# One core of Trainium2: attention, a mixture of experts and a gated product in one kernel, with the work at its stage edges moved

## The chip, the core and the metric

The kernel runs on one core of a Trainium2 chip. A core has five engines with an instruction queue each: TensorE (PE, with PEld for its weight loads) multiplies matrices into PSUM banks, VectorE (DVE) and ScalarE (ACT) work elementwise, GpSimd (POOL) does the same more slowly and issues indirect DMAs, SyncE (SP) issues DMAs. The queues run in order and wait for one another by semaphores. The metric is the time of one execution on the device in microseconds (us), lower is better. TensorE's clock has two levels, 1.2 and 2.4 GHz; the profile tells which one was granted.

## What is computed

```python
scores = scale * np.matmul(q, k.transpose(0, 1, 3, 2))          # 4 batches, 8 heads, 576 tokens, 64 dims
mask = (rel >= 0) & (rel < 128)                                 # causal, window of 128
scores = np.where(mask, scores + bias[None], -1000000000.0)     # bias: a slope per head times distance
attn = np.exp(scores - max); attn = attn / (sum(attn) + 1e-09)
x = matmul(attn, v)                                             # as 2304 rows of 512
...
e_idx = np.argmax(x @ w_gate + modality_bias[modality_id], axis=1)   # one of 8 experts for each row
out[mask] = gate_w[mask, None] * (np.maximum(x[mask] @ w1[e], 0.0) @ w2[e])   # 512 -> 1024 -> 512
...
a = x @ w1; b = x @ w2                                          # 512 -> 1024
return ((a * b @ w3) @ w_out)                                   # w3 1024 x 1024, w_out 1024 x 512
```

All is float32. Large products are made of three, from a high part of each factor and the low part that is left: high x high, high x low, low x high (the function `three`).

## The kernel before

The kernel writes the queue of each engine by hand, and sets the order between them by semaphores. It has four stages.

**Attention** runs over 16 pairs of heads (`pair` on each engine; the first pair is written out, twelve are in a loop, three are written out again). For each of five query tiles of a pair PE makes the scores of two heads (line 1148), DVE adds the bias and takes the maximum (line 835), ACT makes the exponentials (line 615), PE transposes them (line 1139), and they are multiplied with v (lines 1180 to 1190). The end of a pair lies in the next one: DVE makes the reciprocals of the sums (`inverse_sums`, line 802), copies the product out (line 797), keeps the logits of the gate (`keep_logits`, lines 817 and 820) and normalises (`normalise`, line 811). POOL prepares the bias tables (`mask_bias`, two selections for each head, and `stage_bias`, line 443, a copy of two heads' tables) and copies the rows of x (`keep_rows`, line 489). SP loads q, k and v two pairs ahead, and each load waits until the buffer is free.

Beside the attention the kernel prepares w3 x w_out, a product that is needed in the last stage only. w3 comes in FC = 8 rows of 128 x 1024 (`load_late`, line 324), w_out in four pieces (`load_wout`). POOL splits them: `split_row_half` (lines 496 and 498) half a row of w3 in each of six pairs, for rows 0 to EARLY - 1 = 2; then `split_wout` (lines 502 and 505) one of eight parts of w_out in each of eight pairs, behind a wait for all four pieces; last `low_row` (line 510) for row 3. The rows share six buffers.

**Dispatch.** After the last pair DVE finds the expert of each token (lines 883 to 899), PE counts tokens with two products (lines 1261 and 1262), DVE works out the slot of each token (line 917, `slots_ready`), and POOL scatters x into expert order in DRAM with 20 indirect DMAs (line 534). Then SP loads the first tile of sorted x (line 392), and PE transposes it (`transpose_sx`, line 1278). Meanwhile PE multiplies the rows of w3 with w_out (`late_times_wout`, lines 1131 to 1133, 24 products for a row), ACT brings the results out of PSUM (`late_rows_out`, line 650), and DVE works out the tables that steer the expert steps: the counts (line 965, `experts_ready`), then tile, gate and side of each step (line 994, `tables_ready`). Between those stand DVE's low parts of rows 4 to 7 (`low_row`, line 922) and of the first expert's weights (`first_expert_low`, line 1000). ACT loads and splits the weights of the experts (lines 592 and 660).

**Expert steps.** There are 18 to 25 steps; each takes a tile of 128 sorted rows through one expert. How many there are is known only at run time, so the last ones stand behind branches: PE, DVE and SP read the count into a register, and steps beyond LIKELY = 20 stand in a body that is jumped over when there are none (line 1377 on PE). `no_steps` then raises the semaphores that the missing steps would have raised.

**Last stage.** The result y is transposed in tiles (`transpose_y_tile`, line 1270), split by ACT (line 739) and DVE (line 1099), and goes in six blocks through w1, w2 (lines 1393 to 1395) and w3 x w_out.

The line numbers here are those of the kernel before.

Of the kernel before, what the change touches and what calls it, by code (L numbers as in the profile page):

```python
# [5 lines left out]
ALU = mybir.AluOpType  # L6
ACT = mybir.ActivationFunctionType
# [7 lines left out]
P = 128  # L15
# [4 lines left out]
def attention_moe_kernel(nc, shape, q, k, v, modality, w_gate, mod_bias, w1, w2, m_w1, m_w2, m_w3, m_wout, out):  # L20
# [26 lines left out]
    EARLY = 3  # L47
# [81 lines left out]
    row_bufs = [R_EVEN + n * CH * 4 for n in (6, 7, 5, 2, 3)] + [o.at]  # L129
    neg_s = [o(f"neg_s{j}", [P, 2 * P]) for j in range(5)]  # L130
    bias = o("bias", [P, H * 2 * P])
    assert o.at >= row_bufs[-1] + 2 * F * 4
# [9 lines left out]
    assert o.at <= R_STAGE  # L142
# [6 lines left out]
    row_buf = (0, 1, 2, 3, 4, 0, 1, 5)  # L149
# [8 lines left out]
    r = Region(R_STEP)  # L158
# [49 lines left out]
    with ExitStack() as ctx:  # L208
# [3 lines left out]
        def sem(name):  # L212
# [7 lines left out]
        qk_ld = [sem(f"qk_ld{j}") for j in range(2)]  # L220
        v_ld = [sem(f"v_ld{j}") for j in range(2)]
# [10 lines left out]
            sem, ("chain", "centred", "exp_ready", "onehot_ready", "ranks_psum"))  # L232
        slots_ready, experts_ready, tables_ready, scattered, meta_ld, gates_ready, y_cleared = map(
# [74 lines left out]
        def _(sp):  # L308
# [14 lines left out]
            def load_late(g):  # L323
                sp.dma_start(row_landed[row_buf[g]], m_w3[g]).then_inc(late_ld[g], 16)

            load_qk(0, 0)
            load_v(0, 0)
            load_qk(1, 1)
# [34 lines left out]
            with sp.Fori((EARLY + 1 + WOUT_LOADS) // 2, PAIRS // 2 - 1) as it:  # L363
# [6 lines left out]
            load_late(EARLY)  # L370
            load_late(EARLY + 1)
# [6 lines left out]

            for g in range(EARLY + 2, FC - 1):
                sp.wait_ge(late_psum, g - EARLY - 1)  # L380
                load_late(g)
                store_late(g - EARLY - 2)
            for g in range(FC - EARLY - 3, FC - 2):
                store_late(g)
# [32 lines left out]
        def _(pool):  # L417
            pool.memset(ident, 0.0).then_inc(ident_zeroed, 1)
# [4 lines left out]
            pool.iota(rel, [[1, 2 * P]], base=-P, channel_multiplier=-1,  # L423
                      allow_small_or_imprecise_dtypes=True).then_inc(rel_ready, 1)
# [5 lines left out]

            def mask_bias(h):
                pool.wait_ge(bias_scaled, h + 1)
                tab = bias[:, h * 2 * P:(h + 1) * 2 * P]

                pool.affine_select(out=tab, in_=tab, compare_op=ALU.is_ge, fill=MASKED / scale, base=P,
                                   pattern=[[-1, 2 * P]], channel_multiplier=1).then_inc(bias_ready, 1)
                pool.wait_ge(bias_ready, 2 * h + 1)
                pool.affine_select(out=tab, in_=tab, compare_op=ALU.is_ge, fill=MASKED / scale, base=WINDOW - 1 - P,
                                   pattern=[[1, 2 * P]], channel_multiplier=-1).then_inc(bias_ready, 1)
# [18 lines left out]
            for pair in range(HP):  # L458
                mask_bias(2 * pair)
                mask_bias(2 * pair + 1)  # L460
                if pair < 2:
                    pool.wait_ge(bias_ready, 4 * pair + 4)
                    stage_bias(pair, pair)
                if pair == 0:
                    clear_buffers()
            pool.wait_ge(bias_ready, 2 * H)
# [24 lines left out]
            def split_row_half(g, n):  # L491
                part = slice(n * (F // 2), (n + 1) * (F // 2))
                hi, lo, landed = [t[row_buf[g]][:, part] for t in (row_hi, row_lo, row_landed)]
# [13 lines left out]
            def low_row(g):  # L507
                j = row_buf[g]
# [960 lines left out]
```

## Time and profile before

| | us |
|---|---|
| median of three runs | 746.46 |
| lowest and highest | 746.12, 747.12 |
| the profiled execution | 745.97 |
| its span, from the first to the last instruction | 744.2 |
| TensorE busy in it | 707.5 (95%) |
| VectorE busy | 303.3 (41%) |
| ScalarE busy | 195.8 (26%) |
| GpSimd busy | 207.7 (28%) |

Attention takes the stretch up to about 127 us, the dispatch up to about 182, the expert steps up to about 422, the last stage the rest. Times of rows are counted from the start of the span. An idle time in brackets at the end of a row is that of the engine just before it, with what ended it.

### The profile page before, as it was taken

To read this page: it belongs to the slowest core of one execution; us is meant where nothing else is said; L and a number is where in the kernel's file an instruction comes from. 1 tells how busy PE (TensorE), PEld (TensorE's weight loads), DVE (VectorE), ACT (ScalarE), POOL (GpSimd) and SP (SyncE) were. 2 spreads that over 40 slices of the span, in tenths; PEclk is the share of its full clock that TensorE was granted. 3 is DMA by queue.
4 is the path that set the end of the run, shared out by engine and by line. 5 is a ranking of instruction groups with operands and counts; after the bars stand their busy time and mean duration, and the time that the engine had idled before them with its cause. 6 is when DMAs were issued, how large, how long until landed. Compare 5 with 4: busy or idle time off the path is not lost.

```text
span 744.2 us, 14283 instructions
## 1 busy us (share of the span) xinstructions
PE 707.5 (95%) x4536; PEld 615.2 (83%) x4537; DVE 303.3 (41%) x815; ACT 195.8 (26%) x530; POOL 207.7 (28%) x222
## 2 busy tenths in 40 slices
PE   5999999996899999999999599999999999999995
PEld 4777777875788888888888499899899998998994
DVE  4888887960754545444444411211212112112111
ACT  5889896332120000000031132122021121121210
POOL 6353443585252000000044052122122122122221
PEclk9999999998999999999999889999999999999999
DMA  5466351597443010000025130100200101100001
GB/s 172 157 223 204 117 160 65 207 310 216 145 133 137 14 28 17 25 23 19 28 88 182 34 96 0 71 15 1 85 0 15 70 0 43 42 0 29 15 1 42
DMA packets 28742, 60.13 MB, mean 81 GB/s; under 512 B 7840, under 2 KB 7840, under 8 KB 28704
## 3 DMA queue, kind: packets, MB, share of 16 engines
q1 hardware_dynamic: 20448, 35.48, 14.9%
q10 hardware_dynamic: 5344, 14.68, 5.8%
q0 software_dynamic: 2912, 9.48, 3.3%
q8 instruction: 23, 0.38, 0.2%
q14 instruction: 15, 0.12, 0.1%
HBM read 44.12 MB, written 11.57 MB: 75 GB/s over the span
## 4 chain that ended last, share of the span: by engine, by line
PE 85%; ACT 4%; POOL 4%; issue 3%; DVE 2%; DMA 1%; DVEq 0%; SPq 0%; ACTq 0%; POOLq 0%
PE bank4and L1131 5%; PE bank4and L1133 5%; PE bank4and L1132 5%; PE bank0and L1393 5%; PE bank0and L1395 5%; PE bank0and L1394 5%; PE bank6and L1131 5%; PE bank6and L1133 5%; PE bank2and L1393 5%; PE bank6and L1132 5%; PE bank2and L1394 4%; PE bank2and L1395 4%; PE bank0and L1133 4%; PE bank0and L1132 4%; PE bank0and L1131 4%; PE bank6and L1180 3%
## 5 line engine op out<-in xcount | busy, mean ns | idle before, releaser
L539 POOL TENSOR_TENSOR wall<-stage,wall 128x2048 fp32r<-128x2048 f32 (+1 forms) x10 | 46.0, 4600 | 210.4 <-ACT wall L725 155.3
L1108 DVE TENSOR_TENSOR ab_sb<-a_sb,bank2and 128x384 f32<-128x384 f32 x48 | 26.6, 554 | 176.3 <-PE bank2and L1395 176.3
L562 POOL TENSOR_TENSOR abT_lo<-ab_sb,abT_hi 128x384 fp32r<-128x384 f32 x48 | 48.7, 1014 | 145.0 <-ACT abT_hi L750 145.0
L615 ACT ACTIVATE prob<-neg_s,neg_max 128x256 f32<-128x256 f32 (+2 forms) x160 | 74.2, 471 | 0.0
L746 ACT ACTIVATE a_sb<-bank0and 128x384 f32<-128x384 f32 x48 | 23.6, 492 | 176.2 <-PE bank0and L1395 176.2
L1393 PE MATMUL bank0and<-yT_hi,wall 128*128 128x384 f32 x192 | 65.1, 339 | 1.5 <-DVE yT_lo L1099 1.5
L1395 PE MATMUL bank0and<-yT_hi,wall 128*128 128x384 f32 x192 | 64.9, 338 | 0.0
L1394 PE MATMUL bank0and<-yT_lo,wall 128*128 128x384 f32 x192 | 64.9, 338 | 0.0
L1393 PE MATMUL bank2and<-yT_hi,wall 128*128 128x384 f32 x192 | 64.5, 336 | 0.0
L1394 PE MATMUL bank2and<-yT_lo,wall 128*128 128x384 f32 x192 | 64.4, 335 | 0.0
L1395 PE MATMUL bank2and<-yT_hi,wall 128*128 128x384 f32 x192 | 64.3, 335 | 0.0
L1131 PE MATMUL bank4and<-wall,hT_hi 128*128 x152 | 60.8, 400 | 2.4 <-DVE hT_lo L1036 1.7
L1131 PE MATMUL bank0and<-wall,sx_hi 128*128 x152 | 60.7, 400 | 0.6 <-DVE sx_lo L1022 0.6
L1133 PE MATMUL bank4and<-wall,hT_lo 128*128 x152 | 59.5, 392 | 0.0
L1133 PE MATMUL bank0and<-wall,sx_lo 128*128 x152 | 59.3, 390 | 0.0
L1132 PE MATMUL bank4and<-wall,hT_hi 128*128 x152 | 59.3, 390 | 0.0
L1132 PE MATMUL bank0and<-wall,sx_hi 128*128 x152 | 59.2, 390 | 0.0
L1131 PE MATMUL bank6and<-wall,abT_hi 128*128 128x512 f32 x144 | 57.6, 400 | 0.0
L1133 PE MATMUL bank6and<-wall,abT_lo 128*128 128x512 f32 x144 | 56.3, 391 | 0.0
L1132 PE MATMUL bank6and<-wall,abT_hi 128*128 128x512 f32 x144 | 56.1, 389 | 0.0
L725 ACT ACTIVATE wall<-stage 128x2048 fp32r<-128x2048 f32 x4 | 7.7, 1917 | 166.1 <-PE bank4and L1133 150.8
L1027 DVE TENSOR_SCALAR h_sb<-bank0and 128x512 f32<-128x512 f32 x40 | 25.7, 685 | 52.9 <-PE bank0and L1133 52.9
(222 smaller groups left out, 1442.2 us busy)
## 6 DMA issues: line engine op xcount, KB each, us to landing
stage<-in_moe_w ACTq DMA_DIRECT2D x12, 1024.0 KB, 5.1
x_cur<-x_sorted SPq DMA_DIRECT2D x28, 256.0 KB, 2.7
qT<-in_q SPq DMA_DIRECT2D x16, 320.0 KB, 3.0
kT<-in_k SPq DMA_DIRECT2D x16, 320.0 KB, 3.4
v_sb<-in_v SPq DMA_DIRECT2D x16, 320.0 KB, 4.3
row_landed<-in_moe_w SPq DMA_DIRECT2D x8, 512.0 KB, 4.2
y_cur<-y_sb SPq DMA_DIRECT2D x5, 768.0 KB, 3.6
wout_sb<-in_moe_w_out SPq DMA_DIRECT2D x4, 512.0 KB, 5.3
```

The lines of the kernel that those rows point to most:

```text
L539: return pool.tensor_tensor(wall[:, ds(lo_at, CH)], stage[j % 2], wall[:, ds(hi_at, CH)].bitcast(F32), ALU.subtract)
L562: pool.tensor_tensor(abT_lo[:, f, :], ab_sb[f % 2], abT_hi[:, f, :].bitcast(F32), ALU.subtract).then_inc(ab_lo_done, 1)
L615: act.activation(prob[u][0:rows, 0:nk], neg_s[u % 5][0:rows, 0:nk], ACT.Exp, scale=-1.0, bias=neg_max[0:rows, u:u + 1], accum_out=rowsum[j ...
L746: act.activation(a_sb[f % 2], bank[f % 2][:, 0:BN], ACT.Copy).then_inc(a_ready, 1)
L1027: ins = dve.tensor_scalar(h_sb[:, n * 512:(n + 1) * 512], bank[n], 0.0, None, ALU.max)
L1108: dve.tensor_tensor(ab_sb[f % 2], a_sb[f % 2], bank[2 + f % 2][:, 0:BN], ALU.mult).then_inc(ab_ready, 1)
L1131: pe.matmul(dst, hi, whi, start=begin, stop=False)
L1132: pe.matmul(dst, hi, wlo, start=False, stop=False)
L1133: return pe.matmul(dst, lo, whi, start=False, stop=end)
L1393: pe.matmul(dst, wall[:, at:at + P], yT_hi[:, kc, :], start=(kc == 0), stop=False)
L1394: pe.matmul(dst, wall[:, at:at + P], yT_lo[:, kc, :], start=False, stop=False)
L1395: ins = pe.matmul(dst, wall[:, at + LO:at + LO + P], yT_hi[:, kc, :], start=False, stop=(kc == KC - 1))
```

## The change

- **Start.** SP loads the first 256 columns of q and k of pair 0 first, then the rest; q and k of pair 1 are loaded by ACT. PE multiplies the table `rel` with itself into a bank that nobody reads, six times while it waits for the first load and twice within the first pair. ACT runs one Exp on a column of `rel`. POOL writes the masked bias tables of the first pair straight into their staging tile, clears the buffers behind that, and copies the tables back later. DVE's wait for the cleared buffers moves from ahead of the first pair to its end; PE's waits for the identity matrix and ACT's memsets move or go.
- **Attention.** EARLY is 5: POOL splits a whole row of w3 in each of five pairs, behind a new wait for the reciprocals of the pair, and then w_out in eight pairs behind the same wait. The pieces of w_out are loaded with the rows of w3. Each row has a buffer of its own, and row 3 is split within attention.
- **Dispatch.** The ranks products stand behind row 0. DVE's low parts of rows 5 to 7 stand together behind the counts. DVE's first two subtractions for the first expert wait for a new semaphore, `rows_sent`, which POOL raises behind its last indirect DMA. ACT takes row 2 out of PSUM before it waits for the counts, and loads the second matrix of the first expert only when the first tile of x has landed. One chunk of row 7 on PE moves into the first expert step.
- **End of the expert steps.** The condition is turned round on PE and DVE, so that the case without further steps stands first; on PE the transposes of the third tile of y stand within each of the two branches.

```diff
-    EARLY = 3
+    EARLY = 5
+    WARM = 6
...
             for p in range(2, EARLY + 1):
                 next_v(p, p % 2)
                 next_qk(p + 2, p % 2)
                 load_late(p - 1)
-            for n in range(WOUT_LOADS):
-                p = EARLY + 1 + n
-                next_v(p, p % 2)
-                next_qk(p + 2, p % 2)
-                load_wout(n)
+                load_wout(p - 2)
...
-            for p in range(1, 2 * EARLY + 1):
+            for p in range(1, EARLY + 1):
                 feed_pair(p // 2, p % 2)
-                split_row_half((p - 1) // 2, (p - 1) % 2)
+                pool.wait_ge(rinv_step, p * 2 + 2)
+                for n in range(2):
+                    split_row_half(p - 1, n)
                 keep_rows(p // 2, p % 2)
             pool.wait_ge(wout_ld, WOUT_LOADS * 16)
...
+            pool.memset(mid[:, 0, 0, 0:1], 0).then_inc(rows_sent, 1)
...
-            act.wait_ge(ident_ready, 1)
+            for dst, src in ((qT, q), (kT, k)):
+                act.dma_start(dst[1], src[1]).then_inc(qk_ld[1], 16)
+            act.wait_ge(rel_ready, 1)
+            act.activation(den[:, 0:1], rel[:, 0:1], ACT.Exp)
...
+            late_rows_out(FC - 2)
+            act.wait_ge(x_ld[0], 16)
             for j in range(2):
                 act.wait_ge(lo_done, j + 1)
                 load_chunk(expert_chunk(expert_of(0), j + 2), j, stage_ld)
-            late_rows_out(FC - 2)
...
             dve.sem_inc(normed, 1)
-            dve.wait_ge(cleared, 1)
             all_pairs(dve, pair)
...
-            low_row(EARLY + 2)
-            low_row(EARLY + 3)
+            for g in range(EARLY, FC):
+                low_row(g)
...
-            low_row(FC - 1)
             dve.wait_ge(pair_bias_ready, PAIRS + 2)
+            dve.wait_ge(rows_sent, 1)
             first_expert_low(range(2))
...
+            def warm_up(n):
+
+                for _ in range(n):
+                    pe.matmul(bank[7][:, 0:P], rel[:, 0:P], rel[:, 0:P], start=True, stop=True)
...
-            pe.wait_ge(qk_ld[0], QK_LOADS)
-            pe.wait_ge(pads_set, 5)
+            pe.wait_ge(rel_ready, 1)
+            warm_up(WARM)
+            pe.wait_ge(qk_first, QK_LOADS)
             scores(0, 0, 0)
...
-            with pe.If(steps > LIKELY):
+            with pe.If(steps < LIKELY + 1):
+                pe.wait_ge(sx_ready, LIKELY + 2)
+                pe.wait_ge(y_added, E + 2)
+                transpose_y_tile(2, y_sb, bank[4])
+                no_steps(ROUNDS - LIKELY)
+            with pe.Else():
                 with pe.Fori(LIKELY // 2, ROUNDS // 2) as it:
                     maybe_two_steps(it)
-            with pe.Else():
-                no_steps(ROUNDS - LIKELY)
+                pe.wait_ge(sx_ready, ROUNDS + 2)
+                transpose_y_tile(2, y_sb, bank[4])
```

On POOL, this stands between the row copies of two pairs of attention in the kernel before (`row_landed` is a landed row of w3, `row_hi` and `row_lo` its parts; the numbers tell buffers apart):

```order
L489 COPY x_sb<-xo_67 128x5x128
L443 COPY pair_bias_95<-bias 128x512
L496 CAST row_hi_118<-row_landed_120 128x512
L498 TENSOR_TENSOR row_lo_119<-row_landed_120,row_hi_118 128x512
L489 COPY x_sb<-xo_68 128x5x128
```

And in the changed kernel:

```order
L498 COPY x_sb<-xo_67 128x5x128
L450 COPY pair_bias_95<-bias 128x512
L505 CAST row_hi_118<-row_landed_120 128x512
L507 TENSOR_TENSOR row_lo_119<-row_landed_120,row_hi_118 128x512
L505 CAST row_hi_118<-row_landed_120 128x512
L507 TENSOR_TENSOR row_lo_119<-row_landed_120,row_hi_118 128x512
L498 COPY x_sb<-xo_68 128x5x128
```

The second half of the row has moved into the same pair.

On DVE, in the dispatch, these are the long subtractions behind the slots in the kernel before, with the short operations of the tables left out (`wall` holds the split weights of the experts; line 1000 is in a helper and printed only where its order is fixed):

```order
L917 CAST slot_idx<-slotf 128x20
L922 TENSOR_TENSOR row_lo_131<-row_landed_132,row_hi_130 128x1024
...
L965 CAST tab_count<-count_f 128x4
L922 TENSOR_TENSOR row_lo_119<-row_landed_120,row_hi_118 128x1024
L922 TENSOR_TENSOR row_lo_122<-row_landed_123,row_hi_121 128x1024
...
L994 TENSOR_SCALAR tab_side<-tab_side 128x28
L922 TENSOR_TENSOR row_lo_134<-row_landed_135,row_hi_133 128x1024
```

And in the changed kernel:

```order
L929 CAST slot_idx<-slotf 128x20
...
L976 CAST tab_count<-count_f 128x4
L934 TENSOR_TENSOR row_lo_134<-row_landed_135,row_hi_133 128x1024
L934 TENSOR_TENSOR row_lo_137<-row_landed_138,row_hi_136 128x1024
L934 TENSOR_TENSOR row_lo_140<-row_landed_141,row_hi_139 128x1024
...
L1005 TENSOR_SCALAR tab_side<-tab_side 128x28
L1011 TENSOR_TENSOR wall<-stage_143,wall 128x2048
```

Nothing long is left between the slots and the counts, three subtractions stand behind the counts, and the first expert's follows on the tables, behind its new wait.

On PE, this is the end of the expert steps in the kernel before, from the transposes of two tiles of y to the first product of the last stage; the body that is jumped over stands between the second and the third piece:

```order
L1270 MATMUL bank6and<-ident,y_sb 128x128 x8
L1377 COMPARE_AND_BRANCH
L1378 UNCONDITIONAL_BRANCH
...
L1378 COMPARE_AND_BRANCH
L1377 UNCONDITIONAL_BRANCH
L1380 UNCONDITIONAL_BRANCH
L1270 MATMUL bank4and<-ident,y_sb 128x128 x4
L1393 MATMUL bank0and<-yT_hi,wall 128x384
```

And in the changed kernel:

```order
L1290 MATMUL bank6and<-ident,y_sb 128x128 x8
L1399 COMPARE_AND_BRANCH
L1290 MATMUL bank4and<-ident,y_sb 128x128 x4
L1399 UNCONDITIONAL_BRANCH
L1405 UNCONDITIONAL_BRANCH
...
L1405 COMPARE_AND_BRANCH
L1290 MATMUL bank4and<-ident,y_sb 128x128 x4
L1404 UNCONDITIONAL_BRANCH
L1420 MATMUL bank0and<-yT_hi,wall 128x384
```

The transposes of the third tile now stand ahead of the jump over that body (line 1399, unconditional), to which only four transposes at its end are added.

## Rows read from the trace of the kernel before

**Rows 1.** A wait of PE: us in total, times, longest us.
```profile
PE bank4and L1270 <- issue: 3.7, 1, 3.7
```

**Rows 2.** Timeline of the start: start us, us, engine, line, operation.
```profile
4.77 0.80 PE L1148 MATMUL bank0and<-kT,qT 64*128 64x128 f32 x4 [4.77 <-DMA kT<-in_k]
...
7.05 0.29 DVE L835 CUSTOM_DVE_ANT_0 neg_s<-bank0and,pair_bias 128x128 f32<-128x128 f32 x1 [2.72 <-POOL zero L455]
...
7.45 1.28 ACT L615 ACT_TABLE_LOAD   x1 [7.31 <-DVE neg_max L835]
...
14.78 0.29 DVE L835 CUSTOM_DVE_ANT_0 neg_s<-bank4and,pair_bias 128x128 f32<-128x128 f32 x1 [2.03 <-POOL pair_bias L443]
```

**Rows 3.** Timeline of DVE: where the third and the fourth pair begin.
```profile
23.20 0.28 DVE L835 CUSTOM_DVE_ANT_0 neg_s<-bank0and,pair_bias 128x128 f32<-128x128 f32 x1
...
30.34 0.28 DVE L835 CUSTOM_DVE_ANT_0 neg_s<-bank4and,pair_bias 128x128 f32<-128x128 f32 x1
```

**Rows 4.** Timeline around 70 us: POOL's wait for w_out, and DVE.
```profile
69.62 0.69 DVE L797 COPY oT<-bank6and 128x512 f32<-128x512 f32 x1 [0.29 <-PE bank6and L1190]
...
70.40 0.62 POOL L443 COPY pair_bias<-bias 128x512 f32 x1 [3.36 <-DMA wout_sb<-in_moe_w_out]
...
71.77 1.28 POOL L505 TENSOR_TENSOR wout_lo<-wout_sb,wout_hi  x1 [0.19 <-POOL wout_hi L502]
...
72.46 0.64 DVE L820 TENSOR_TENSOR lgp<-lg_heads 128x40 f32 x1
...
77.17 0.69 DVE L797 COPY oT<-bank6and 128x512 f32<-128x512 f32 x1 [0.29 <-PE bank6and L1190]
```

**Rows 5.** Load of a row, line 820 behind it; landings of row loads up to 80 us.
```profile
28.64 1.53 SPq L324 DMA_DIRECT2D row_landed<-in_moe_w  x1
...
36.62 0.20 DVE L820 TENSOR_TENSOR lgp<-lg_heads 128x40 f32 x1
...
DMA to landing us min/median/max: 3.6/5.2/5.7
```

**Rows 6.** Timeline behind the last pair, DVE and POOL.
```profile
130.87 0.33 DVE L892 TENSOR_TENSOR onehot<-lg,top 128x160 f32<-128x160 f32 x1
...
131.62 2.44 POOL L510 TENSOR_TENSOR row_lo<-row_landed,row_hi 128x1024 fp32r<-128x1024 f32 x1 [6.50 <-ACT row_hi L637]
...
132.18 2.06 DVE L897 TENSOR_TENSOR onehot<-wt,top 128x160 f32<-128x160 f32 x1
```

**Rows 7.** The scatter: line 534 (ns min/median/max), its landings, and the timeline.
```profile
L534 POOL DMA_INDIRECT x_sorted<-x_sb,slot_idx x20: 910/971/2647, 139.5 to 168.6; - x20
...
DMA to landing us min/median/max: 2.9/6.0/9.2
...
158.01 2.29 DVE L1000 TENSOR_TENSOR wall<-stage,wall 128x2048 fp32r<-128x2048 f32 x1 [0.66 <-ACT wall L660]
...
158.50 2.65 POOL L534 DMA_INDIRECT x_sorted<-x_sb,slot_idx  x1 [0.30 <-issue]
...
168.65 0.91 POOL L534 DMA_INDIRECT x_sorted<-x_sb,slot_idx  x1 [0.30 <-issue]
...
174.52 7.78 POOL L548 MEMSET y_sb<- 128x9216 f32 x1 [4.96 <-DMA x_sorted<-x_sb,slot_idx]
```

**Rows 8.** PE behind its wait for x; busy times, granted clock (before last two), DMA.
```profile
178.30 1.12 PE L1278 MATMUL bank4and<-ident,x_cur 128*128 128x128 f32 x4 [5.79 <-DMA x_cur<-x_sorted]
...
174.50:181.30 6.80, 3.00 (x9) 2.57 (x10) 1.38 (x2) 1.09 (x1) 6.78 (x1) 0.50 0.67 164
```

**Rows 9.** Two branches of PE (ns), its first product of the last stage, granted clock.
```profile
L1377 PEldq COMPARE_BRANCH  x1: 4092/4092/4092, 421.2 to 421.2; - x1
...
L1351 PEldq COMPARE_BRANCH  x3: 68/220/307, 384.3 to 408.8; - x3
...
428.51 0.66 PE L1393 MATMUL bank0and<-yT_hi,wall 128*128 128x384 f32 x1 [1.50 <-DVE yT_lo L1099]
...
423.70:433.90 10.20, 6.47 (x21) 6.13 (x22) 1.98 (x3) 5.14 (x5) 4.38 (x1) 0.50 0.41 104
```

More of the change, by code:

```diff
@@ L369, in _ @@
             sp.wait_ge(pv_done, PAIRS * PVS)
-            load_late(EARLY)
-            load_late(EARLY + 1)
+            for g in range(EARLY, FC - 1):
+                load_late(g)
             sp.wait_ge(pair_bias_ready, PAIRS + 2)
@@ L377, in store_late @@
                 sp.dma_start(w34_rows[:, g, :], late_out[g % 2]).then_inc(late_st[g % 2], 16)
[L379 to L383, printed above, removed]
+            for g in range(FC - 2):
                 store_late(g)
@@ L456, in clear_buffers @@
                 pool.sem_inc(xo_free, 2)
[L458 to L461, printed above, removed]
+            clear_buffers()
+            for pair in range(1, HP):
+                for h in (2 * pair, 2 * pair + 1):
+                    mask_future(h)
+                for n in range(2):
+                    mask_far(2 * pair + n, table(2 * pair + n), 4 * pair + 1 + n)
+                if pair == 1:
                     pool.wait_ge(bias_ready, 4 * pair + 4)
[L463 to L466, printed above, removed]
+                    stage_bias(1, 1)
+            pool.tensor_copy(bias[:, 0:4 * P], pair_bias[0].rearrange("p h c -> p (h c)")).then_inc(bias_ready, 1)
+            pool.wait_ge(bias_ready, 2 * H + 1)
             pool.memset(ones, 1.0).then_inc(tri_ready, 1)
@@ L492, in split_row_half @@
                 part = slice(n * (F // 2), (n + 1) * (F // 2))
-                hi, lo, landed = [t[row_buf[g]][:, part] for t in (row_hi, row_lo, row_landed)]
+                hi, lo, landed = [t[g][:, part] for t in (row_hi, row_lo, row_landed)]
                 if n == 0:
@@ L519, in _ @@
             with pool.Fori(0, FC // 2) as it:
[L520 to L521 removed]
+                for j in range(2):
+                    half = it + (EARLY + 1) // 2
                     feed_pair(half, j)
[L523 removed]
+                    pool.wait_ge(rinv_step, half * 4 + (j * 2 + 2))
+                    split_wout(it * 2 + j)
                     keep_rows(half, j)
[L525 to L527 removed]
+            for j in range(2):
+                feed_pair(PAIRS // 2 - 1, j)
+                keep_rows(PAIRS // 2 - 1, j)
             pool.wait_ge(slots_ready, 1)
@@ L691, in _ @@
                 load_chunk(expert_chunk(expert_of(0), j), j, stage_ld)
-            for g in range(2, FC - 4):
+            for g in range(3, FC - 4):
                 late_rows_out(g)
@@ L854, in pair @@
                     normalise(p - 1, 1 - j)
+                else:
+                    dve.wait_ge(cleared, 1)
             def each(t, n=E):
@@ L1262, in _ @@
             pe.matmul(bank[1][:, 0:E * CB], ones, ohe, start=True, stop=True).then_inc(ranks_psum, 1)
-            late_times_wout(1, range(3, FC))
-            for g in range(2, FC - 1):
+            for g in range(1, FC - 1):
                 late_times_wout(g, range(FC))
@@ L1329, in step @@
             def step(s, j, half):
+                if isinstance(s, int) and s == 0:
+                    late_times_wout(FC - 1, range(FC - 1, FC))
                 transpose_h(s)
```

96 lines of the change are left out of this document (50 added, 46 removed).

## The prediction

> **What bounds the kernel now.** I read the page first: TensorE (PE) is busy 95% of the span, so the kernel can only get shorter where PE stands still, works at the low one of its two clock levels, or is held back by a slower partner. The table of PE's waits then says where: 5.8 us for the sorted rows of x [rows 8], 3.7 us put down to "issue" [rows 1]; the first keys cost 4.8 us at the start [rows 2]. None of these is in a long loop; all are at edges between stages, which is what the change touches. The reader should see in the timeline of the start [rows 2] that PE begins at 4.77, but VectorE (DVE) begins only at 7.05, released by a memset of GpSimd (POOL), and that the table load of ScalarE (ACT), 1.28 us, comes after DVE's first result. The first pairs are slow: the second one takes 23.20 - 14.78 = 8.42 us, the third 7.14 [rows 2, 3]. At the dispatch, the chain is DVE (rank of each token) -> POOL (20 indirect DMAs that scatter x) -> SyncE (load of tile 0) -> PE. At the end of the expert steps, one branch of PE's sequencer lasts 4.09 us [rows 9].
>
> **The start.** (a) The first bias tables are masked straight into their staging tile, and the wait for the cleared buffers moves behind the first pair, so DVE no longer waits for the memset that released it at 7.05 [rows 2]. It now needs PE's first scores. They come with the loads: 256 of 640 columns of q and k instead of all. Bounds: landing as before (PE at 4.77 and 0.6 us of scores, DVE at 5.4, -1.6) and an estimate of 4.0 for PE if less than half the bytes land 0.8 us sooner (DVE at 4.6, -2.5). (b) ACT's dummy Exp loads the table while nobody waits: -1.28, of the same chain [rows 2]. (c) The second pair takes 1.3 us too long though no wait of that size stands in it. I put that down to PE's low level, which a kernel that has just begun would have; eight dummy products and a denser start may raise it earlier. At most this gives back 8.42 - 7.14 = 1.3 us of the second pair, at least nothing. Sum -2.9 to -5.1; I take -3.8, with half of (c). What is late next: the weights of the gate, which SyncE loads only after the memset; PE waits for them in the first pair, and that is why I do not take the far end.
>
> **Attention.** (d) The four pieces of w_out are loaded with the rows of w3, two pairs apart from the end of the row splits, not one; POOL's wait of 3.36 us for the last piece goes [rows 4]. That wait pushed the split of w_out onto DVE's small addition of line 820, which took 0.64 instead of 0.20 us. The next oT copy came 77.17 - 69.62 = 7.55 us after the one before, against 7.14 normally [rows 3, 4]: such a delay goes through in full. Gain -0.4. (e) The price: POOL now splits a whole row of w3 in each of five pairs (two casts, as long as the copy of this size at 70.40, 0.62, and two subtractions of 1.28, as at 71.77, one behind the other: 3.9 us with the gaps [rows 4]), where it split half a row in each of six. SyncE issues the load of a row 7.98 us ahead of line 820 (28.64 and 36.62), and it lands 3.6 to 5.7 us after that, median 5.2 [rows 5]. Landing at 5.2, the second subtraction lies at 7.85 to 9.13 and holds line 820 for 1.15 us; landing at 5.7 only the second cast is in the way, 0.3; at 3.6 nothing. The mean is 0.5, and it is paid in four pairs, as row 0 is loaded long before: +2.0, bounds 0 and 4 x 1.28 = +5.1. The new wait for the reciprocals costs POOL nothing: it holds the splits and the row copy queued behind, and the next bias table has over 4 us of room.
>
> **Dispatch.** (f) POOL's split of row 3 after the last pair is gone. While it ran (2.44 us), DVE's line 897 took 2.06 us; its neighbour of the same size takes 0.33 [rows 6]. The ranks product stands right behind row 0 now; PE gets there at about the time the one-hots are ready, so it neither waits nor holds the chain. Everything up to the slots is earlier by 2.06 - 0.33 = 1.7. (g) POOL issues 20 indirect DMAs, 0.97 each in the median, and 0.30 between. The slow ones lie over DVE's long subtractions: the one at 158.50 took 2.65 and ended 0.8 us behind line 1000 [rows 7]. Issuing took 168.65 + 0.91 - 139.52 = 30.0 us; 20 x 0.97 + 19 x 0.30 = 25.1, so 4.9 is lost. In the new order the two subtractions of the first expert wait for the last issue, and of four row subtractions three remain, in one go. I let them cost 1.5: -3.4 (bounds: 2.5 lost, -2.4; 0.8 lost, -4.1). (h) The last scatter landed 174.52 - 168.65 = 5.9 us after its issue, while expert weights were loading; scatters take 2.9 to 9.2, median 6.0 [rows 7]. The next weights now wait for x: 0 to -3.0, I take -0.9. So x arrives at 178.3 - 6.0 = 172.3. PE has filler until about 170.4: its products end at 172.5, less the chunk of row 7 that moved behind (0.7), less a wait of about 1.4 near 151 for an eviction that ACT now does before it waits for the expert count. It stands still for 1.9 instead of 5.79 [rows 8]. (i) PE worked at the low level from 174.5 to 181.3 [rows 8]; its first transposes took 1.12. With the shorter wait the level may stay: 0 to -1.4, I take -0.7. Dispatch -6.7; bounds -4.0 (nothing from h and i, the low end of g) and -8.1, where PE has no gap left. The new waits: behind DVE's wait for the last issue stand the two subtractions, which PE needs some 5 us later; behind ACT's wait for x stand the second matrices of the first expert, needed about 18 us after x.
>
> **End of the expert steps.** (j) The branch order is swapped, and the transposes of the third y tile stand in the branch that is taken. The branch at line 1377 held PE's sequencer for 4.09 us; a nearer one, line 1351, 0.31 at most [rows 9]. But the order of instructions shows that the far jump is not removed: it stands behind the transposes now (line 1399), over the same body. So the transposes come at once (done about 422.7), then 0.6 for drain and counts, then 4.09: the products of the last stage begin at 427.3 instead of 428.51 [rows 9]. -1.2. The other end: the new jump costs as little as line 1351. Then the split of y by ACT and DVE is last, about 424.8 (-3.7), and the 2.2 us at the low clock from there to 433.9 go too: -5.9.
>
> The Trainium skill, Runtime: NRT & Kernel Launch, "Instruction fetch mechanics", says that a taken branch to a target outside the fetched window waits for the fetch. By that rule the new jump is as dear as the old, which is my -1.2; the swap as a cure would give the -5.9.
>
> **Sum.** -3.8 - 0.4 + 2.0 - 6.7 - 1.2 = -10.1 us. The profiled execution took 745.97 us, 0.5 below the median of 746.46, so 735.9 in its terms and **736.3** as a median.
>
> **Rivals.** *A, the far jump disappears.* For it: line 1351 is cheap. Against it: the body jumped over is as long as before. 4.7 more: 731.6. *B, the splits hold DVE for a whole subtraction in each of four pairs, or the scatter gives little.* For it: landing at 5.2 is the median, and the queue gets a w_out piece behind every row. 3.1 more from (e): 739.4; or the low end of the dispatch: 739.0. With half of the other, up to 741. *C, slower.* One mechanism: POOL's row splits hold DVE for all of their 3.9 us, not for the one small addition. Five pairs would cost 19 instead of 2 us, 753. It decides from 12.1 / 5 = 2.4 us a pair. For it: what hits line 820 goes through in full [rows 4]. Against it: only line 820 and the reciprocals of a pair read SBUF alone, and the half-row splits of before left the third pair at 7.14 [rows 3]. *D, the clock gives all.* (c) and (i) in full instead of by half: 0.65 + 0.7 more, 735.0. *E, the change doesn't do what it says at the scatter:* POOL's slow issues come from full DMA queues, not from DVE's subtractions, and stay as they are. (g) is nothing, x comes 3.4 later: 739.7. For it: the weights of the first expert load in the same stretch. Against it: the issue at 158.50 ends just behind line 1000, and most of the 20 take 0.97 [rows 7]. The Trainium skill, SBUF — State Buffer, "Who interferes with whom", speaks for E: a tensor_tensor of VectorE was not seen to stall the descriptors of GpSimd's DMAs, since it takes only the read side of the shared port.
>
> **Chances.** Forecast with its neighbours (D among them, 733.5 to 738.5) 0.60; A 0.12; B 0.17; E 0.08; C 0.03. The range holds all but the far ends of A and B: 730 to 741.5. A measurement here tells 0.2%, 1.5 us, from no change. Only C, or a sum of all low ends, is not faster by that: faster 0.95, same 0.02, slower 0.03.
>
> **What would show it.** Start: DVE's first op near 4.6 to 5.4, no table load between its result and the first Exp, second pair under 8 us. Attention: line 831 of the new kernel (was 820) over 0.6 us in up to four pairs, and those pairs over 7.14. Dispatch: issues of the scatter in 26 to 27.5 us, x at 172 less what the start gained, a PE wait for x of 1 to 3 us. End: a branch of about 4 us at line 1399 and PE's wait before the last stage still over 3 us. I am wrong if the pairs with row splits reach 9 us, or if the jump is short.

## The result, and the profile after

| us | before | after |
|---|---|---|
| median of four runs | 746.29 | **735.27** |
| lowest and highest | 745.62, 747.12 | 733.28, 736.98 |
| the profiled execution | 745.97 | 736.98 |
| its span | 744.2 | 735.2 |

The ratio is 0.984 (95% interval 0.981 to 0.987). The forecast was 736.3, in the range 730 to 741.5. The profiled execution of the changed kernel is the slowest of its four, so rows come from it and, where they vary, from further executions.

The waits of TensorE (PE) in the kernel after (engine, operation, what it waited for: us in total, times, longest):

```profile
PE bank0and L1420 <- issue: 4.3, 1, 4.3
PE bank2and L1153 <- ACT probT L619: 3.7, 9, 1.0
PE bank0and L1162 <- DMA kT<-in_k: 2.1, 2, 1.3
```

The wait for x of [rows 8] is not in this list; the one for the jump, 3.7 in [rows 1], now leads it, and has moved to the first product of the last stage. The timeline of the start:

```profile
1.72 1.28 ACT L610 ACT_TABLE_LOAD   x1 [1.58 <-PEq L1469]
...
5.04 0.80 PE L1162 MATMUL bank0and<-kT,qT 64*128 64x128 f32 x4 [0.83 <-DMA kT<-in_k]
...
6.09 0.29 DVE L846 CUSTOM_DVE_ANT_0 neg_s<-bank0and,pair_bias 128x128 f32<-128x128 f32 x1 [2.23 <-PE bank0and L1162]
...
8.72 1.22 PE L1162 MATMUL bank0and<-kT,qT 64*128 64x256 f32 x4 [1.30 <-DMA kT<-in_k]
...
14.79 0.29 DVE L846 CUSTOM_DVE_ANT_0 neg_s<-bank4and,pair_bias 128x128 f32<-128x128 f32 x1 [1.20 <-PE bank4and L1162]
...
22.25 0.28 DVE L846 CUSTOM_DVE_ANT_0 neg_s<-bank0and,pair_bias 128x128 f32<-128x128 f32 x1
```

Against [rows 2], the table load is hidden, and VectorE (DVE) begins 0.96 earlier. But PE's first scores are later (4.77 before), the third tile of scores waited 1.30 for the second part of k, and the second pair begins where it did (14.78 before). What the start gains lies in the second pair, which takes 22.25 - 14.79 = 7.46 us and not the 8.42 of [rows 2, 3]. The addition of the logits, held in pairs with row splits, in the timeline of DVE, and the same neighbour that took 2.06 in [rows 6]:

```profile
35.68 0.20 DVE L831 TENSOR_TENSOR lgp<-lg_heads 128x40 f32 x1
...
42.82 0.23 DVE L831 TENSOR_TENSOR lgp<-lg_heads 128x40 f32 x1
...
50.09 0.42 DVE L831 TENSOR_TENSOR lgp<-lg_heads 128x40 f32 x1
...
57.38 0.51 DVE L831 TENSOR_TENSOR lgp<-lg_heads 128x40 f32 x1
...
132.84 0.33 DVE L909 TENSOR_TENSOR onehot<-wt,top 128x160 f32<-128x160 f32 x1
```

The scatter: the line of its 20 issues (ns min/median/max) and the timeline of its end, against [rows 7, 8]:

```profile
L541 POOL DMA_INDIRECT x_sorted<-x_sb,slot_idx x20: 903/972/1964, 138.3 to 163.6; - x20
...
163.63 0.91 POOL L541 DMA_INDIRECT x_sorted<-x_sb,slot_idx  x1 [0.31 <-issue]
...
164.75 4.49 DVE L1011 TENSOR_TENSOR wall<-stage,wall 128x2048 fp32r<-128x2048 f32 x2 [9.98 <-POOL mid L543]
...
167.32 7.80 POOL L556 MEMSET y_sb<- 128x9216 f32 x1 [2.66 <-DMA x_sorted<-x_sb,slot_idx]
...
171.36 0.60 PE L1298 MATMUL bank4and<-ident,x_cur 128*128 128x128 f32 x4
```

The issues take 138.28 to 164.54 = 26.3 us and not 30.0, the last lands 3.7 and not 5.9 after it began, and PE goes over to the transposes of x without a wait, at the high level (0.60, not 1.12). The jump, the first product behind it, and two stretches by windows (us from:to, length, busy us of PE, PEld, DVE, ACT, POOL with counts, granted clock, DMA share, GB/s):

```profile
L1399 PEldq COMPARE_BRANCH  x2: 78/1766/3455, 413.4 to 415.6; - x2
...
419.19 0.66 PE L1420 MATMUL bank0and<-yT_hi,wall 128*128 128x384 f32 x1 [4.27 <-issue]
...
124.88:128.30 3.42, 3.42 (x22) 2.63 (x19) 2.53 (x10) 0.71 (x2) 0.00 (x0) 0.50 0.17 41
418.43:425.26 6.83, 6.07 (x19) 6.10 (x20) 0.00 (x0) 2.00 (x2) 6.83 (x2) 0.50 0.48 118
```

The jump is there (3.46 us, 4.09 in [rows 9]), and the low level around it lasts 6.8 instead of 10.2 us. New is a low stretch at 124.88, where [rows 8, 9] have none: PE was at work there without a break, at half speed, some 1.7 us lost.

Both kernels were profiled a second time (b1_before_again, r1_after_again, below). By stages, in us; "first row copy" is POOL's copy of line 489 (498 after), "first of w3" PE's first product of w_out and w3:

| | before | again | after | again |
|---|---|---|---|---|
| start to first row copy | 23.35 | 25.50 | 22.40 | 19.10 |
| to first of w3 | 103.38 | 105.06 | 104.24 | 103.65 |
| to transposes of x | 51.57 | 52.66 | 44.72 | 44.20 |
| to first product of the experts | 3.27 | 3.16 | 2.30 | 2.43 |
| to last addition to y | 238.59 | 238.66 | 238.78 | 238.77 |
| to first product of the last stage | 8.35 | 8.39 | 6.75 | 6.97 |
| to the end | 315.68 | 315.63 | 316.00 | 315.97 |

### The profile page after: what moved, and what is told of

Same layout as the page of the kernel before. It is cut to its first block, busy times and chain, and to the rows that moved or that the text cites. A ratio compares the mean times of both kernels' runs of the same rounds, so it can differ in the third digit from the quotient of the medians.

```text
span 735.2 us, 14351 instructions
## 1 busy us (share of the span) xinstructions
PE 709.6 (97%) x4552; PEld 617.1 (84%) x4553; DVE 301.9 (41%) x814; ACT 194.0 (26%) x529; POOL 208.9 (28%) x230
## 4 chain that ended last, share of the span: by engine, by line
PE 89%; ACT 5%; DVE 2%; issue 2%; DMA 1%; DVEq 0%; SPq 0%; POOL 0%; ACTq 0%; POOLq 0%
PE bank4and L1145 5%; PE bank4and L1147 5%; PE bank4and L1146 5%; PE bank0and L1420 5%; PE bank6and L1147 5%; PE bank6and L1145 5%; PE bank0and L1422 5%; PE bank6and L1146 5%; PE bank0and L1421 5%; PE bank2and L1420 5%; PE bank2and L1422 5%; PE bank2and L1421 5%; PE bank0and L1145 4%; PE bank0and L1147 4%; PE bank0and L1146 4%; PE bank6and L1194 4%
## 5 line engine op out<-in xcount | busy, mean ns | idle before, releaser
L1119 DVE TENSOR_TENSOR ab_sb<-a_sb,bank2and 128x384 f32<-128x384 f32 x48 | 26.6, 555 | 178.4 <-PE bank2and L1422 178.4
```

Of the source, the lines that this page charges most:

```text
L1119: dve.tensor_tensor(ab_sb[f % 2], a_sb[f % 2], bank[2 + f % 2][:, 0:BN], ALU.mult).then_inc(ab_ready, 1)
```

## The experiments

**b1_before_again, r1_after_again: each kernel once more.**

> The kernel before once more, for a second sight of its start. If its late full level (17.49) is a property of the kernel, it is at 17 again, with the first row copy at 23.3. If it is chance, it lies anywhere from 8 us on, and the first row copy comes up to 3 us sooner, with a time down to 744.

> The changed kernel once more. If the second parts of q and k at 8.72 us and the low level at 124.88 were chance, neither stands here (in d1_no_rows_sent and j2_products_first, whose start is the same, the third tile of scores began at 7.4), and the time is 733 to 735. If they belong to the kernel, they are there again, at 736 to 737.

Measured: before 750.83, after 732.87. The table has the stages. The full level came at 22.18 and not 17.49 in the one, at 4.68 and not 12.24 in the other; the third tile of scores of r1_after_again began at 6.74, and its only low stretch in mid-kernel is that at the jump, while b1_before_again has one of its own at 128.0. So the late second part and the low level at 124.88 were chance. The start is what varies from execution to execution: four more kernels below have the changed kernel's code up to the last pair, and their first row copies come at 20.25 (d1), 22.67 (j2), 19.59 (j0) and 20.00 (h2). The mean of the six is 20.7, that of the two of before 24.4.

In the six the copy follows the moment at which the full level comes: at 4.68, 4.93, 8.48, 8.72, 12.24 and 16.62 us, with copies at 19.10, 19.59, 20.00, 20.25, 22.40 and 22.67. At like moments the two kernels lie close, 16.62 and 22.67 (j2) against 17.49 and 23.35 (before). So most of the difference of the means hangs on when the level rises. Whether the change brings that forward, two executions of the kernel before do not show.

**s1_no_warmup: no products of `rel`.**

```diff
-            warm_up(WARM)
...
-                    warm_up(1)
```

> The changed kernel without any of its products of rel with rel. Theory: these products raised TensorE's clock early. Without them the full level comes near 17.5 us, as in the kernel before, not at 12.24, the first row copy is about 0.95 later than 22.40, and the time is 736.2 against 735.3. Rival: the level rises by the attention's own work, and the products only stand in the way of the scores and transposes of the first pair (two lots of 0.7 us): first row copy near 21.5, time 734.3.

Measured: 735.93 (734.86 to 736.92), ratio 0.985 (0.981 to 0.989). The level rose at 11.48 and the first row copy came at 20.72, though k landed late (5.80). From PE's first scores to that copy it took 14.92 us; s2_whole_loads, with all products and a level that rose at about the same time (10.91), took 20.80 - 4.63 = 16.17. The theory's level and copy missed, though the median is near its 736.2. What the rival says of the four products inside the pair holds in part: they cost up to 1.2 us, an upper estimate, as the two kernels differ in their loads and in the six products at the front too. Where the level rose early none of it is seen: from DVE's first operation of the first pair to that of the second it takes 5.37 and 5.39 us in r1_after_again and j0_old_order, with the products, and 5.44 and 5.46 in c1_combined and c1_again (below), without.

One pair of attention took 8.32 us in this profile. PE stood still in it for 1.16 us until 42.26, just behind the landing of v at 42.15, 8.0 us after its issue behind a row of w3 and a piece of w_out.

**s2_whole_loads: first loads as before.**

```diff
-            for dst, src in ((qT, q), (kT, k)):
-                sp.dma_start(dst[0][:, 0:2 * P], src[0][:, 0:2 * P]).then_inc(qk_first, 16)
...
+            load_qk(0, 0)
             load_v(0, 0)
+            load_qk(1, 1)
...
-                act.dma_start(dst[1], src[1]).then_inc(qk_ld[1], 16)
```

> The changed kernel with the first loads as in the kernel before: q and k of pair 0 undivided, then v, then q and k of pair 1, all on SyncE. Theory: the start gained only 0.95 us, since the second parts of q and k land at 8.7 us, late behind the first parts and beside ScalarE's loads of pair 1. Undone, TensorE's third tile of scores starts near 7.4 instead of 8.72, the first row copy comes near 21.2 instead of 22.40, time 734.1 against 735.3. Rival: the first pair's length is set by the chain between the engines and not by the loads: first row copy stays at 22.4, time 735.3.

Measured: 736.0 (733.26 to 738.15), ratio 0.985 (0.980 to 0.990). The first row copy came at 20.80 as expected, the time did not follow. In the seven profiles with undivided loads (two of before, five of these kernels) PE's first scores begin at 4.62 to 4.79; in the seven with parts and ScalarE's (ACT's) loads, at 4.82 to 5.90. So the smaller first load, beside loads of ACT, lands later, not sooner; the two were not tried apart. The gain was given back in attention. Its timelines of GpSimd (POOL) and DVE:

```profile
31.22 0.61 POOL L503 CAST row_hi<-row_landed 128x512 fp32r<-128x512 f32 x1 [2.01 <-DMA row_landed<-in_moe_w]
31.91 1.27 POOL L505 TENSOR_TENSOR row_lo<-row_landed,row_hi 128x512 fp32r<-128x512 f32 x1
33.13 0.61 POOL L503 CAST row_hi<-row_landed 128x512 fp32r<-128x512 f32 x1
33.81 1.27 POOL L505 TENSOR_TENSOR row_lo<-row_landed,row_hi 128x512 fp32r<-128x512 f32 x1
...
34.07 1.07 DVE L827 TENSOR_TENSOR lgp<-lg_heads 128x40 f32 x1
...
42.01 1.13 DVE L827 TENSOR_TENSOR lgp<-lg_heads 128x40 f32 x1
...
57.14 0.76 DVE L827 TENSOR_TENSOR lgp<-lg_heads 128x40 f32 x1
```

POOL waits for the row, the second subtraction begins at 33.81, and DVE's addition, begun behind it, ends only when it does (35.08 and 35.14). The pairs, from one oT copy to the next, took 7.94, 7.99 and 7.64 and not 7.14 us. The Trainium skill, SBUF — State Buffer, "Who interferes with whom", says that a DVE instruction with two inputs in SBUF contends with a GpSimd instruction that reads SBUF, and that the order of issue decides who waits. The trace agrees: in the kernel after, the addition at 35.68 began 0.14 ahead of a subtraction and took 0.20.

**a1_rows_earlier: s2_whole_loads, rows 1 to 4 loaded a pair earlier.**

```diff
             load_late(0)
+            load_late(1)
...
-                load_late(p - 1)
+                if p < EARLY:
+                    load_late(p)
```

> The kernel of s2_whole_loads with the loads of rows 1 to 4 of w3 issued one pair earlier. There three of the pairs with row splits took 7.94, 7.99 and 7.64 us from one oT copy to the next, each with VectorE's small addition of the logits at 1.07, 1.13 and 0.76 us and not 0.20, and the nine oT copies from pair 1 on spanned 59.35 us. Theory: the splits lie over that addition because the row lands late. Landed a pair earlier, the splits run from the reciprocals on and are over before it: the addition takes 0.20 in all, the span of the nine copies is 57.5 and the time 1.8 less than that of s2_whole_loads with the same start, 734.2. Rival: a whole row split is too long for its place wherever it starts, or the denser loads hold others up: 59 us and more, no gain.

Measured: 733.79 (730.68 to 735.57), ratio 0.981 (0.979 to 0.984). The line of the addition, first of s2_whole_loads, then of this kernel:

```profile
L827 DVE TENSOR_TENSOR lgp<-lg_heads x16: 199/201/1127, 19.8 to 129.2; 128x40 f32 x12, 128x40 f32<-128x40 f32 x4
```

```profile
L829 DVE TENSOR_TENSOR lgp<-lg_heads x16: 199/201/201, 21.4 to 128.8; 128x40 f32 x12, 128x40 f32<-128x40 f32 x4
```

Nothing is held any more, and the nine oT copies span 57.33 us against 59.35. The same span is 57.67 and 58.55 in the two profiles of before (behind its wait for w_out the addition takes 0.64 and 1.04; in the second the low level of the start also reaches into the span's first pair, 7.63), and 57.71, 57.93, 57.90, 57.50, 59.08 and 58.38 in the six with the changed kernel's code. The median alone shows no gain over s2_whole_loads, as the intervals overlap; this profile also has a low stretch of 3.4 us within the expert steps, from 405.74, and they take 240.5 and not 238.8.

**d1_no_rows_sent: DVE's subtractions back under the scatter.**

```diff
-            dve.wait_ge(rows_sent, 1)
```

> The changed kernel without VectorE's wait for the last indirect DMA, so that the two subtractions of the first expert (2.25 us each) lie at about 156.7 and 163.2, under the scatter. Theory: each holds one issue until about 0.84 us behind its end. The 20 issues take 29 us instead of 26.3, x comes 2.8 later, TensorE waits for it about 2.5 us, time 738 against 735.3. Rival (slow issues come from full DMA queues): 26.3 us stay, no wait of TensorE, 735.3.

Measured: 735.29 (734.46 to 739.68), ratio 0.986 (0.981 to 0.991). Its timeline of DVE and POOL:

```profile
152.79 2.29 DVE L1011 TENSOR_TENSOR wall<-stage,wall 128x2048 fp32r<-128x2048 f32 x1 [1.57 <-ACT wall L670]
...
153.88 2.04 POOL L541 DMA_INDIRECT x_sorted<-x_sb,slot_idx  x1 [0.30 <-issue]
...
159.62 2.29 DVE L1011 TENSOR_TENSOR wall<-stage,wall 128x2048 fp32r<-128x2048 f32 x1 [4.54 <-ACT wall L670]
...
159.94 2.75 POOL L541 DMA_INDIRECT x_sorted<-x_sb,slot_idx  x1 [0.31 <-issue]
```

Each subtraction holds one issue, until 0.84 and 0.78 us behind its own end (155.08 and 161.91). The issues take 134.73 to 163.91 = 29.2 us, as expected, and PE waits 1.6 us for x where it waits for none otherwise. The median does not show that against the spread of the start; the stage does, 45.7 us from the first product of w3 to the transposes of x against 44.2 in r1_after_again. Rival E of the prediction is refuted: the two slow issues come with the two subtractions and go with them. The Trainium skill, SBUF — State Buffer, "Who interferes with whom", did not see a tensor_tensor stall descriptors; these rows differ, and they decide.

**h2_weights_early: d1_no_rows_sent, and ACT's wait for x gone.**

```diff
-            act.wait_ge(x_ld[0], 16)
```

> The kernel of d1_no_rows_sent without ScalarE's wait for x as well, so that the second matrices of the first expert load during the last issues of the scatter. Theory: the last scatter then lands late behind the weights, 5.9 us after its issue as in the kernel before and not 2.65 as in d1_no_rows_sent. TensorE waits for x 4.9 us and not 1.6: time 738.6. Rival: the weights do not hold the scatter up, landing 2.7 us after the issue, time as d1_no_rows_sent, 735.3.

Measured: 737.85 in one run. The price is as expected, the place is not:

```profile
165.94 7.79 POOL L556 MEMSET y_sb<- 128x9216 f32 x1 [1.63 <-DMA x_sorted<-x_sb,slot_idx]
166.85 0.36 SPq L389 DMA_DIRECT2D x_cur<-x_sorted  x1
168.44 6.51 SPq L389 DMA_DIRECT2D x_cur<-x_sorted  x1
172.43 1.11 PE L1296 MATMUL bank4and<-ident,x_cur 128*128 128x128 f32 x4 [4.24 <-DMA x_cur<-x_sorted]
```

The scatter landed 165.94 - 163.29 = 2.65 us after its last issue, no later than in d1. But the weights were issued only from 165.70, 0.2 ahead of that landing, so this run does not test whether they hold up a scatter. In the kernel before they were issued at 165.33, and the third scatter from the end, of 165.22, landed after 7.65 us, the same one in the kernel after (161.21) after 3.93. What the weights hold up here is the load of x: issued at 166.85, landed about 172.4, 5.5 us, where d1's took 3.0. PE waits 4.2 and not 1.6.

**j0_old_order: the old order of the branches.**

```diff
-            with pe.If(steps < LIKELY + 1):
-                pe.wait_ge(sx_ready, LIKELY + 2)
-                pe.wait_ge(y_added, E + 2)
-                transpose_y_tile(2, y_sb, bank[4])
-                no_steps(ROUNDS - LIKELY)
-            with pe.Else():
+            with pe.If(steps > LIKELY):
                 with pe.Fori(LIKELY // 2, ROUNDS // 2) as it:
                     maybe_two_steps(it)
-                pe.wait_ge(sx_ready, ROUNDS + 2)
-                transpose_y_tile(2, y_sb, bank[4])
+            with pe.Else():
+                no_steps(ROUNDS - LIKELY)
...
+            pe.wait_ge(y_added, ROUNDS)
+            transpose_y_tile(2, y_sb, bank[4])
```

> The changed kernel with the order of the branches and the place of the third tile's transposes as in the kernel before, on TensorE and VectorE. Theory: the swap only moved the jump behind the transposes. Undone, the last stage begins 8.35 us behind the last addition to y, as before, and not 6.75: +1.6, a time of 736.9 against 735.3. Rival: nothing, 735.3.

Measured: 734.09 in one run, with an early start, so only the stage counts: from the last addition to y to the last stage 7.58 us. Its jump took 3.34. Without the jump that is 4.24, as before (8.35 - 4.09 = 4.26); the new order needs 6.75 - 3.46 = 3.29, and 3.26 in r1_after_again. The other five with the new order lie at 3.25 to 3.30. To the start of the last stage the order is worth 0.96; the rest of the 1.6 in the table is a jump that happened to be shorter. It varies between 3.3 and 4.3 us over all profiles. Up to the end of the kernel the 0.96 is not seen in this profile: from the last addition it takes 322.75 us, and 321.6 to 322.9 with the new order.

**j2_products_first: 24 products ahead of the jump.** (`gated` gets its range of `f` as an argument, and is taken without the first outside.)

```diff
                 no_steps(ROUNDS - LIKELY)
+                gated(0, True, range(0, 1))
...
                 transpose_y_tile(2, y_sb, bank[4])
+                gated(0, True, range(0, 1))
...
-            gated(0, True)
+            gated(0, True, range(1, FC))
```

> The changed kernel with the first 24 products of the last stage moved ahead of the jump, a copy of them in each of the two branches. Theory: the 3.5 us of the jump are a stall of the sequencer alone, and queued products cover it. The last stage starts at about 417.4 instead of 419.19, when the split of y is done, and behind the 24 products a gap of at most 1 us is left: -1.8, or up to -4.5 if the clock then stays at its high level, so 730.8 to 733.5 against 735.3. Rival: the engine runs dry at the jump wherever it stands, so the 3.5 us come behind the 24 products: 735.3.

Measured: 732.59 (729.34 to 735.08), ratio 0.980 (0.975 to 0.985). PE's waits from 410 to 430 us, and the jump:

```profile
PE bank0and L1407 <- DVE yT_lo L1110: 2.5, 1, 2.5
PE bank6and L1290 <- DVE y_sb L1056: 1.2, 1, 1.2
```

```profile
L1416 PEldq COMPARE_BRANCH  x2: 78/1956/3835, 411.9 to 418.0; - x2
```

The jump took 3.84 us from 417.95, and no wait for issue is left: queued products, at the low level up to 419.39, cover all of it. The last stage begins 5.01 us behind the last addition to y and not 6.75, the low stretch is 3.4 and not 6.8 us, and the last stage takes 315.03 and not 316.00: 2.7 us together.

The part behind the start of the last stage is not shown to be the edit's: d1_no_rows_sent, h2_weights_early and a1_rows_earlier, whose jump stands where the changed kernel has it, also have a low stretch of 3.4 us there, and a last stage of 314.8. From the last addition to y to the end it takes 321.6 to 322.9 us in the seven profiles with the changed kernel's order and 319.6 to 320.0 in the four with products ahead of the jump, 2.6 less in the mean.

**c1_combined: all that helped.** a1_rows_earlier and j2_products_first together, without the products inside the first pair.

> The kernel of a1_rows_earlier, with the first products of the last stage ahead of the jump (as in j2_products_first), and without the two lots of two products of rel with rel inside the first pair (the six at the front stay). Theory: the gains add up. Start: these two lots cost 1.2 of the first pair, so the first row copy comes at 19.5 us; attention without held additions; last stage 5.0 us behind the last addition to y. Time 729. Rival: the gains of the start are lost at the next stage edge, as in s2_whole_loads, and only the 2.7 of the last stage are left: 732.6.

Measured: **728.85** (728.33 to 729.04), ratio 0.976 (0.974 to 0.978), by the ratios about 6 us under the changed kernel. First row copy at 18.72, no held addition, 5.01 us to the last stage.

**c1_again and c2_no_products: with and without the six products at the front.**

```diff
-            warm_up(WARM)
```

> The kernel of c1_combined once more, as the partner of c2_no_products on the same chip: 728.9 again. Its full clock level came at 6.09 us; other kernels with the same six products at the front had it between 4.93 and 16.62.

> The kernel of c1_combined without the six products of rel with rel at the front, so with none at all. Theory: they bring the full clock level forward. Without them it comes at 11 us or later (11.48 in s1_no_warmup, 17.49 in the kernel before), the first row copy comes at 20 to 22 us instead of 18.72, time 730 to 732. Rival: when the level rises is decided by the attention's own work and by chance, so the same spread and the same median, 728.9.

Measured: 729.99 (728.43 to 731.7), ratio 0.978 (0.976 to 0.979), and 730.98 (729.23 to 731.83), ratio 0.979 (0.978 to 0.981). The level rose at 5.34 and 9.46 us, the first row copies came at 18.66 and 19.44. That points the theory's way, but the intervals overlap: whether these products pay stays open.

In c2_no_products the level stays high through the jump, which takes 4.33 us from 413.97, and there the 24 products do not cover it:

```profile
416.90 0.34 PE L1403 MATMUL bank2and<-yT_hi,wall 128*128 128x384 f32 x1
418.36 0.45 PE L1401 MATMUL bank0and<-yT_hi,wall 128*128 128x384 f32 x1 [1.13 <-issue]
```

Over all profiles the level rose between 4.68 and 16.62 us (ten with them), at 11.48 and 9.46 (two without, new start), at 17.49 and 22.18 (before).

## Why the prediction was right, and where it was not

The forecast of 736.3 lies 1.0 above the median, the 735.9 for the profiled execution 1.1 below it. Several terms were off in opposite directions.

- **(a), (b), (c), start, -3.8.** In the profiled pair it was -0.95, between the means of six profiles and of two -3.8. That the sum hits the means is luck, as its parts are off in opposite directions. (a) and (b) were to start the second pair 3.15 earlier; it starts where it did in the profiled pair and 1.8 earlier in the means (12.9 against 14.8). The second pair itself, (c), gave 1.0 and, in the means, 1.9, where I had taken 0.65 and 1.3 as the most.
  (b) hid the table load as told. In (a) the step "if less than half the bytes land 0.8 us sooner" failed: they landed later. So did the 0.6 us of scores: DVE begins 1.05 behind PE (6.09 and 5.04), and even with undivided loads at 5.66 to 5.75, outside the 4.6 to 5.4 that was to show it. In (c) the slow second pair does go with the low level: by DVE's operations it takes 8.23 to 10.58 us in the four profiles in which the level rose at 16.62 or later, and 7.42 to 7.47 where it rose by 12.3, but for c1_combined and c1_again with their wait for k. The products are not shown to raise the level: without any it came at 11.48 and 9.46. What I did not count is their price inside the first pair, up to 1.2. The Trainium skill, TensorE: Matmul & The Clock Gate, "Part 1: The HAM clock gate", says that the moment of the rise differs between runs of one kernel. The trace agrees: 12.24 and 4.68 us in two executions of the changed kernel.
- **(d), w_out, -0.4.** The pair behind the wait took 7.55 and 7.96 us in the two profiles of before against 7.14, so the wait cost 0.4 in the one and 0.8 in the other.
- **(e), row splits, +2.0.** The mechanism is as predicted, the term was mis-sized: the six profiles lie 0.2 to 1.75 above 57.33, 0.75 in the mean. I had the addition held 0.5 us in each of four pairs. It was held 0.03, 0.22 and 0.31 in the profiled run, since a row that lands a little late lets it start ahead of the subtraction. The two with the latest starts are held least, 0.2 and 0.4; the four earlier ones 0.6 to 1.75, in no order among themselves, and s2_whole_loads gave its whole gain back. The 0.86 that the table shows for the profiled pair is another thing: the nine copies span 57.71 against 57.67 us, and the low stretch at 124.88 costs 0.9 ahead of the first product of w3.
- **(f), -1.7, and (g), -3.4.** (f): the operation went from 2.06 to 0.33, and from DVE's first one-hots (130.87 and 131.54) to its slots (139.05 and 137.81) it takes 6.28 and not 8.18 us, -1.9. (g): 26.3 us against the 26.6 predicted, and d1 shows DVE's subtractions as the cause.
- **(h), -0.9.** Too small: the last scatter landed 2.2 us sooner after its issue. That the weights had held it up is argued from the landings of 7.65 and 3.93 us (at h2, above), and not tested by a run; h2 shows that they hold up the load of x. PE's "stands still for 1.9" became nothing: x landed at about 171.2, and the filler ended at 171.36. From here on the filler is the bound, and a faster scatter gains nothing. The dispatch gave -7.8 in all, forecast -6.7; the far bound of -8.1, where PE has no gap left, does not follow from its own terms, which give 178.3 - 170.4 = 7.9 without the clock.
- **(i), clock, -0.7.** The low stretch before the experts went, and from the transposes to the first product it is 0.97 less, where DVE's split of x is what PE waits for now. The chunk of row 7 that moved behind them lengthened the expert steps by 0.2 only. Not forecast was the low stretch at 124.88; one like it, near the end of attention, is in four of the fourteen profiles, among them the second of the kernel before. Ahead of the fall, from 121.5, PE stood still for 1.3 us in all, and for as much in the like stretch of r1_after_again, where the level held.
- **(j), -1.2.** By the order 0.96, in the profile 1.6. The jump behaves as predicted: moved, not removed.

Rivals: A fell (the jump takes 3.46), and j2 shows the other way to its gain. B's held additions are longest in s2_whole_loads, 2.0 us over 57.33 where B has 5.1, and not in this kernel. C fell: no pair with row splits reached 9 us, the longest took 8.3 (s1_no_warmup). Of D's clock terms (i) gave 0.97 of its 1.4, and (c) gave 1.0 of its 1.3 in the profiled pair and more than that in the means. E is refuted by d1.

Left open: what the front products are worth; what sets the moment of the level's rise; why the level fell at 124.88; whether the weights hold up the scatter. In c1_combined the second pair takes 7.94 us from one oT copy to the next, with 1.09 of a wait for k of pair 2, whose load now stands behind two rows; that load moved ahead of row 1 was not tried.

## What to carry to other kernels

A cost that depends on when a transfer lands should be judged over several profiles, and a gain ahead of it can be eaten by it: look at the next edge before booking it. A far jump that can't be removed can be covered by putting queued products ahead of it, as many as last as long as the jump: at the high level 24 left 1.13 of 4.33 us. Keep two-input subtractions of DVE out of the time in which POOL issues indirect DMAs.

## What was not expected of the hardware

- The first load of 256 columns, with ACT's loads beside it, landed later (scores from 4.82 to 5.90) than the undivided one (4.62 to 4.79).
- The sequencer of PE ran far enough ahead of 24 products to hide a jump of 3.84 us when nearly half of them ran at the low level. At the high level it did not hide all of one of 4.33.
- An issue of an indirect DMA that meets a subtraction of DVE ends 0.8 us behind it, and the next ones take 0.97 and 0.91 (d1_no_rows_sent).
- SyncE's issue of one 256 KB load took 6.51 us at 168.44 in h2_weights_early, while the weights were on their way; the issue of the same load took 1.24 in d1_no_rows_sent.
